# Scores of the first 512 queries: tiles of 128 queries of one head, the two heads on the upper and the lower 64 rows of the array

## The chip, the cores and the metric

One core of a Trainium2 chip runs the whole program. The metric is the device time of one execution in microseconds; the time given for a kernel is the median of several. TensorE (PE, with PEld for the loads of its weights), VectorE (DVE), ScalarE (ACT), GpSimd (POOL) and SyncE (SP, which issues the transfers) each run their own list of instructions and meet at semaphores.

## What is computed

```
scores = q @ k.T / sqrt(64), masked above the diagonal       # B=4, H=8, S=576, D=64
a      = exp(scores - rowmax);  a /= a.sum + 1e-9
local  = a @ v
phi(x) = max(x, 0) + exp(min(x, 0))
mem    = (phi(q) @ M_prev) / (phi(q) . z_prev + 1e-6)
x      = g * mem + (1 - g) * local,   g = sigmoid(beta) per head
h      = x @ w_in  -> piecewise square -> @ w_out            # 2304 tokens, 512 -> 2048 -> 512
out    = h @ w_in2 -> leaky max/min    -> @ w_out2
```

## The kernel before

**The two stages.** The first 285 us or so are the attention, worked in 16 pairs of heads (`PAIRS`). The two projections behind it are one long row of matmuls. The change touches the attention alone. Pairs 0 and 1 stand written out, pairs 2 to 13 are a loop with two pairs in its body, and pairs 14 and 15 stand written out again. In pairs 2 to 13 the engines also round one block of the first projection's weights: DVE makes `w_hi` (`round_weights`, line 508), and POOL makes `w_lo` from it (`split_weights`, line 278).

**The tiles of one pair.** Both heads' q and k are transposed on TensorE, so that head 0 lies on partitions 0 to 63 and head 1 on 64 to 127. Before the change there are nine tiles i = 0 to 8, each of 64 queries of both heads. Tile i meets 64(i+1) keys. Its weights are `q_diag[:, i, :]`, which holds one head's queries in the upper left quarter and the other's in the lower right, and zeros elsewhere. A fp32 matmul runs as two passes, and each pass loads its weights anew, so every product stands twice in the rows. A bf16 matmul `hide` (line 631) then adds the causal mask on the diagonal block of the tile. The scores lie in four PSUM banks, tile i in bank i mod 4.

**What happens to a tile.** DVE takes the minimum of the (negated) scores (`lows`, line 470), ACT makes the exponentials and their sum (`exps`, 313), DVE makes the reciprocal of the sums for a group of tiles (`guards` 481, `inverts` 486) and scales the tiles with it (`scales`, 492). The groups are tiles 0 to 3, then 4 and 5, then 6 and 7, then 8. TensorE turns the 128x128 blocks of the scaled tiles (`turn_prob`, 640: groups 0 to 2 hold the blocks of tiles 0 to 5, groups 3 to 6 those of tiles 6 to 8), ACT copies them to SBUF (`prT_out`, 324), and TensorE multiplies them with v (`values`, 659), the two heads at once on the left and the right 64 columns of the array. `memory` (649) adds the product of phi and M.

**Short names used below.** T0 to T6 are the seven `turn_prob` groups, S0 to S8 the score tiles, H a `hide` matmul, M the `memory` matmuls, Q and K the transposes of the next pair's q and k, V(half, j) the `values` matmuls, and "tails" the three transposes of 64 rows (605).

**The order.** It is written out by hand. TensorE in pair p: T0, S7, M, T1, Q, S8, T2, V(0,0), K, V(0,1), tails, transposes of phi, S0 to S2 of the next pair, V(0,2), T3, T4, S3, V(1,0), T5, S4, V(1,1), T6, S5, V(1,2), S6, V(1,3), V(1,4). T0 waits until tiles 0 to 3 are scaled, T1 until tiles 4 and 5 are. DVE: minima 6, group 4-5 scaled, minimum 7, the norm of phi, minimum 8, group 6-7 and tile 8 scaled, tails of q and k out of PSUM, minima 0 and 1 of the next pair, `phi` (447), minima 2 and 3, `round_weights`, minimum 4, group 0-3 scaled, minimum 5. POOL: phi times z (264), phi times the norm (270), min(q, 0) two pairs ahead (258), `w_lo` (278).

Of the kernel before, what the change touches and what calls it, by code (L numbers as in the profile page):

```python
# [21 lines left out]
P = 128  # L22
# [12 lines left out]
PROB_AT = [sum(P * (j // 2 + 1) for j in range(i)) for i in range(QT + 1)]  # L35

BLOCKS0 = [(j, i) for j in range(KT) for i in range(Q0) if i // 2 >= j]
BLOCKS1 = [(j, i) for j in range(KT) for i in range(Q0, QT) if i // 2 >= j]
GROUPS0 = [BLOCKS0[g:g + 4] for g in range(0, len(BLOCKS0), 4)]
GROUPS1 = [BLOCKS1[g:g + 4] for g in range(0, len(BLOCKS1), 4)]  # L40
NG0, NG1 = len(GROUPS0), len(GROUPS1)
NG = NG0 + NG1

# [20 lines left out]
def fused_kernel(nc, q, k, v, M_prev, z_prev, beta, w1_in, w1_out, w2_in, w2_out, alpha, out):  # L64
# [10 lines left out]
    with top:  # L75
# [20 lines left out]
        with ExitStack() as ctx:  # L96
# [11 lines left out]
            prob = sb("prob", [P, PROB_AT[QT]])  # L108
            prT0 = sb("prT0", [P, len(BLOCKS0), P])
            prT1 = sb("prT1", [P, len(BLOCKS1), P])  # L110
            q_diag = sb("q_diag", [P, QT, P])
# [19 lines left out]
            hide16 = sb("hide16", [P, D], BF16)  # L131
            beta_in = sb("beta_in", [P, H])
# [101 lines left out]
            def attend_gpsimd(pool):  # L234
# [15 lines left out]
                pool.tensor_copy(hide16[:], hide[:]).then_inc(s_const, 1)  # L250

# [46 lines left out]
            def attend_scalar(act):  # L298
# [4 lines left out]
                def exps(p, i):  # L303
                    act.wait_ge(s_low, QT * p + i + 1)
                    if i == 0:
                        act.wait_ge(s_zero, 2)
                        after(act, s_prT, NG * (p - 1) + NG0)
                    if i == Q0:
                        after(act, s_prT, NG * p)
                    n = D * (i + 1)  # L310
                    at = 512 * (i % 4)

                    act.activation(prob[:, PROB_AT[i]:PROB_AT[i] + n], score[:, at:at + n], ACT.Exp,  # L313
                                   bias=low[:, i:i + 1], scale=-1.0,
                                   accum_out=total[:, i:i + 1]).then_inc(s_exp, 1)

                def prT_out(p, g, bank):
                    half = g >= NG0
                    act.wait_ge(s_prT, NG * p + g + 1)
                    if g in (0, NG0):  # L320
                        after(act, s_av, 2 * (p - 1) + 1 + half)
                    at, dst = (4 * (g - NG0), prT1) if half else (4 * g, prT0)
                    n = len((GROUPS0 + GROUPS1)[g])
                    act.activation(dst[:, at:at + n, :].rearrange("p n q -> p (n q)"), turn[:, bank, 0:n * P],  # L324
                                   ACT.Copy).then_inc(s_prT_sb, 1)

                def q_out(p):
                    act.wait_ge(s_turned, 4 * p + 1)
                    for a in range(2):
                        h = slice(a * D, a * D + D)  # L330
                        ins = act.activation(q_diag[h, 0:QT - 1, h], q_bank[h, 0:MAIN].rearrange(
                            "d (i q) -> d i q", q=D), ACT.Copy, scale=-1.0 / D ** 0.5)
                    ins.then_inc(s_qkphi, 1)
# [74 lines left out]
            def attend_vector(dve):  # L408

                dve.memset(prT0[:, 0:4, :], 0.0).then_inc(s_warm, 1)  # L410
# [5 lines left out]
                for a in range(2):  # L416
                    rows, cols = slice(a * D, a * D + D), slice((1 - a) * D, (1 - a) * D + D)
                    for block in (q_diag[rows, :, cols], m_in[0][rows, cols], m_in[1][rows, cols]):
                        dve.memset(block, 0.0)
                for i in range(0, QT, 2):  # L420
                    ins = dve.memset(prob[:, PROB_AT[i + 1] - D:PROB_AT[i + 1]], 0.0)
                ins.then_inc(s_zero, 1)
# [44 lines left out]
                def lows(p, i):  # L467
                    dve.wait_ge(s_score, QT * p + i + 1)
                    at = 512 * (i % 4)
                    dve.tensor_reduce(low[:, i:i + 1], score[:, at:at + D * (i + 1)], AX.X,  # L470
                                      ALU.min).then_inc(s_low, 1)
# [16 lines left out]
                def scales(p, hp, group):  # L488
                    dve.wait_ge(s_inv, 2 * (len(INVERTED) * p + group) + 2)
                    for i in INVERTED[group]:  # L490
                        tile = prob[:, PROB_AT[i]:PROB_AT[i] + D * (i + 1)]
                        dve.tensor_scalar(tile, tile, total_inv[:, i:i + 1], rest2[:, bass.ds(hp, 1)],  # L492
                                          ALU.mult, ALU.mult).then_inc(s_scaled, 1)

                def tails_out(p, bank):
                    dve.wait_ge(s_turned, 4 * p + 3)
                    for a in range(2):
                        h = slice(a * D, a * D + D)
                        ins = dve.tensor_scalar(q_diag[h, QT - 1, h], turn[h, bank, 0:TAIL], -1.0 / D ** 0.5, None,
                                                ALU.mult)  # L500
# [72 lines left out]
            def attend_tensor(pe):  # L573

                pe.wait_ge(s_warm, 1)
                def warm():
                    pe.matmul(acc[:, 0, :], prT0[:, 0, :], prT0[:, 0:4, :].rearrange("p n q -> p (n q)"),
                              start=True, stop=True)
# [3 lines left out]
                pe.wait_ge(s_const, 7)  # L582
# [30 lines left out]
                def scores(p, *tiles):  # L613

                    for i in tiles:
                        if i == 0:
                            pe.wait_ge(s_qkphi, 3 * p + 2)

                        before = {0: QT * p, 2: QT * p - 2, 3: QT * p - 1, 4: QT * p + 1, 5: QT * p + 2,
                                  6: QT * p + 3, 7: QT * p + 4, 8: QT * p + 6}  # L620
                        if i in before:
                            after(pe, s_exp, before[i])
                        n = D * (i + 1)
                        at = 512 * (i % 4)
                        for lo, hi in ((0, min(n, 512)), (512, n)):
                            if lo < hi:
                                pe.matmul(score[:, at + lo:at + hi], q_diag[:, i, :], kT[:, lo:hi],  # L627
                                          start=True, stop=hi < n)
                    for i in tiles:
                        at = 512 * (i % 4) + D * i  # L630
                        pe.matmul(score[:, at:at + D], ident16[:], hide16[:],  # L631
                                  start=False, stop=True).then_inc(s_score, 1)

                def turn_prob(p, g, bank):
                    blocks = (GROUPS0 + GROUPS1)[g]
                    last_tile = max(i for _, i in blocks)
                    pe.wait_ge(s_scaled, QT * p + last_tile + 1)
                    for n, (j, i) in enumerate(blocks):
                        at = PROB_AT[i] + j * P
                        mm = pe.transpose(turn[:, bank, n * P:n * P + P], prob[:, at:at + P], ident[:])  # L640
# [10 lines left out]
                def values(par, half, j):  # L651

                    blocks, src = (BLOCKS1, prT1) if half else (BLOCKS0, prT0)
                    mine = [n for n, (jj, _) in enumerate(blocks) if jj == j]
                    first = blocks[mine[0]][1] - (Q0 if half else 0)
                    rows = slice(0, TAIL if j == KT - 1 else P)
                    last = j == max(jj for jj, _ in blocks)
                    for a in range(2):
                        mm = pe.matmul(acc[a * D:a * D + D, half, first * D:(first + len(mine)) * D],  # L659
                                       v_in[par][rows, j, a, :],  # L660
                                       src[rows, mine[0]:mine[-1] + 1, a * D:a * D + D],
                                       start=False, stop=last)
                    return mm

                def pair(n, par, last=False):
# [6 lines left out]
                    scores(p, 7)  # L672
# [3 lines left out]
                    turn_prob(p, 1, 1 - par)  # L676
                    if not last:
                        turn_q(n + par, 1 - par)
                    scores(p, 8)
# [12 lines left out]
                    else:  # L692
                        turn_tails(p + 1, 1 - par, 1 - par)
                        turn_phi(p + 1, par)
                        scores(p + 1, 0, 1, 2)
# [8 lines left out]
                    else:  # L704
                        scores(p + 1, 3)
# [3 lines left out]
                    if not last:  # L709
                        scores(p + 1, 4)  # L710
# [17 lines left out]
                for i in range(Q0):  # L728
                    scores(0, i)
                warm()  # L730
                scores(0, Q0)
# [331 lines left out]
```

## Time and profile before

| what | us |
|---|---|
| median of 3 runs (lowest, highest) | 1070.06 (1069.71, 1070.33) |
| the profiled execution | 1070.11 |
| span in the profile | 1068.3 |
| TensorE busy in the span | 1050.0 (98%) |
| VectorE busy | 504.8 (47%) |
| ScalarE busy | 376.9 (35%) |
| GpSimd busy | 296.8 (28%) |

The granted clock of TensorE is 1.0 of full speed (2.4 GHz) in the windows of the attention and its mean over the span is 1.00. In all rows times are microseconds from the start of the span unless marked ns. A busy share is an average over the attention and the projections, so what holds one stage has to be read from the timeline of that stage. The ends of matmuls are modelled: the distance from one group's start to the next one's start is the safer reading.

### The profile page before, as it was taken

The page shows a single profiled execution, that of the slowest core. Times are in us where ns is not written, and L with a number is a line of the kernel's source. Part 1 is how long each engine was busy: PE and PEld are TensorE (multiplying, and loading weights), DVE is VectorE, ACT ScalarE, POOL GpSimd, SP SyncE. Part 2 cuts the span into 40 slices and gives each one's busy share as a digit, 9 for nine tenths or more (in the row PEclk, how much of TensorE's full clock was granted, in tenths as well). Part 3 has the DMA queues.
Part 4 walks back from the last instruction along what each step waited for, and adds up shares of the span by engine and source line. Part 5 has one row for each costly group of instructions (what it writes and reads, how often), then busy time and mean ns, then how long its engine had stood idle before and what let it go on. Part 6 is the DMA issues. An engine that isn't in the chain of part 4 may idle for free.

```text
span 1068.3 us, 16242 instructions
## 1 busy us (share of the span) xinstructions
PE 1050.0 (98%) x5434; PEld 823.7 (77%) x5434; DVE 504.8 (47%) x977; ACT 376.9 (35%) x820; POOL 296.8 (28%) x230
## 2 busy tenths in 40 slices
PE   8999999999999999999999999999999999999998
PEld 4655565656788888888888899888888888888897
DVE  7788888887452322232322256752322322232332
ACT  5776676767422322332332233211211211211121
POOL 4244434442132122122222222322222222122222
PEclk9999999999999999999999999999999999999999
DMA  4243333331120000000000003310100100010010
GB/s 95 68 101 90 84 97 82 99 90 24 40 80 1 1 1 1 0 0 0 0 0 0 0 21 99 100 59 1 40 1 1 40 0 0 0 39 0 0 40 20
DMA packets 88614, 37.75 MB, mean 35 GB/s; under 512 B 63745, under 2 KB 82177, under 8 KB 88577
## 3 DMA queue, kind: packets, MB, share of 16 engines
q1 hardware_dynamic: 88576, 37.25, 12.8%
q8 instruction: 23, 0.38, 0.1%
q14 instruction: 15, 0.11, 0.0%
HBM read 32.52 MB, written 4.72 MB: 35 GB/s over the span
## 4 chain that ended last, share of the span: by engine, by line
PE 90%; DVE 4%; ACT 3%; issue 2%; SPq 0%; DMA 0%; ACTq 0%; DVEq 0%; POOL 0%
PE hid L824 37%; PE y L878 37%; PE score L627 5%; PE turn L640 4%; PE acc L659 3%; ACT prob L313 2%; DVE total_eps L481 2%; PE acc L649 1%; PE score L587 1%; DVE prob L492 1%; PE turn L587 1%; ACT prT L324 1%; PE turn L605 0%; DMA z_in<-in_z_prev 0%; DVE total_inv L486 0%
## 5 line engine op out<-in xcount | busy, mean ns | idle before, releaser
L953 POOL TENSOR_TENSOR g_lo<-g_raw,g_hi 128x512 fp32r<-128x512 f32 (+1 forms) x160 | 193.8, 1211 | 611.5 <-ACT g_hi L936 611.5
L936 ACT ACTIVATE g_hi<-g_raw 128x512 fp32r<-128x512 f32 (+1 forms) x160 | 94.6, 591 | 389.6 <-PE y L878 341.3
L824 PE MATMUL hid<-x_hi,w_hi 128*128 128x512 f32 (+1 forms) x480 | 176.8, 368 | 0.0
L824 PE MATMUL hid<-x_hi,w_lo 128*128 128x512 f32 (+1 forms) x480 | 176.6, 368 | 0.0
L824 PE MATMUL hid<-x_lo,w_hi 128*128 128x512 f32 (+1 forms) x480 | 176.6, 368 | 0.0
L989 DVE TENSOR_SCALAR part<-hid,alpha_in 128x512 f32<-128x512 f32 (+1 forms) x80 | 55.8, 697 | 240.2 <-PE hid L824 240.2
L983 DVE TENSOR_SCALAR part<-hid 128x512 f32<-128x512 f32 (+1 forms) x80 | 51.0, 637 | 183.7 <-PE hid L824 183.1
L930 ACT ACTIVATE part<-part,half_col 128x512 f32<-128x512 f32 (+1 forms) x80 | 54.7, 684 | 158.3 <-DVE part L983 158.0
L824 PEld LDWEIGHTS hid<-x_hi,w_hi 128*128 128x128 f32 x480 | 90.5, 189 | 15.5 <-ACT prob L313 0.2
L824 PEld LDWEIGHTS hid<-x_hi,w_lo 128*128 128x128 f32 x480 | 90.5, 189 | 15.1
L824 PEld LDWEIGHTS hid<-x_lo,w_hi 128*128 128x128 f32 x480 | 90.4, 188 | 15.2
L627 PE MATMUL score<-kphiT,q_diag 128*128 128x64 f32 (+7 forms) x320 | 100.7, 422 | 0.0
L313 ACT ACTIVATE prob<-score,low 128x64 f32<-128x64 f32 (+2 forms) x144 | 76.2, 532 | 58.3 <-DVE low L470 58.1
L878 PE MATMUL y<-g_hi,w_hi 128*128 128x512 f32 (+1 forms) x240 | 88.3, 368 | 0.0
L878 PE MATMUL y<-g_lo,w_hi 128*128 128x512 f32 (+1 forms) x240 | 88.3, 368 | 0.0
L878 PE MATMUL y<-g_hi,w_lo 128*128 128x512 f32 (+1 forms) x240 | 88.3, 368 | 0.0
L878 PE MATMUL y<-w_hi,g_hi 128*128 128x512 f32 x216 | 84.2, 390 | 0.0
L878 PE MATMUL y<-w_hi,g_lo 128*128 128x512 f32 x216 | 84.2, 390 | 0.0
L878 PE MATMUL y<-w_lo,g_hi 128*128 128x512 f32 x216 | 84.0, 389 | 0.0
L986 DVE TENSOR_TENSOR g_raw<-hid,part 128x512 f32<-128x512 f32 (+1 forms) x80 | 51.1, 639 | 66.4 <-ACT part L930 66.4
L492 DVE TENSOR_SCALAR prob<-prob,total_inv,rest 128x64 f32<-128x64 f32 (+2 forms) x144 | 77.1, 584 | 4.0 <-DVE total_inv L486 1.3
L470 DVE TENSOR_REDUCE low<-score 128x1 f32<-128x64 f32 (+2 forms) x144 | 67.5, 487 | 23.3 <-PE score L631 22.5
(100 smaller groups left out, 1695.6 us busy)
## 6 DMA issues: line engine op xcount, KB each, us to landing
w_stage<-in_moe_w_in SPq DMA_DIRECT2D x20, 256.0 KB, 2.8
w_stage<-in_moe_w_out SPq DMA_DIRECT2D x20, 256.0 KB, 3.0
q_in<-in_q SPq DMA_DIRECT2D x32, 128.0 KB, 2.4
k_in<-in_k SPq DMA_DIRECT2D x32, 128.0 KB, 2.4
v_in<-in_v SPq DMA_DIRECT2D x32, 128.0 KB, 2.4
out<-w_stage SPq DMA_DIRECT2D x4, 1024.0 KB, 4.2
w_raw<-in_moe_w_in SPq DMA_DIRECT2D x12, 256.0 KB, 2.8
w_raw<-in_moe_w_out SPq DMA_DIRECT2D x12, 256.0 KB, 2.9
```

The lines of the kernel that those rows point to most:

```text
L313: act.activation(prob[:, PROB_AT[i]:PROB_AT[i] + n], score[:, at:at + n], ACT.Exp, bias=low[:, i:i + 1], scale=-1.0, accum_out=total[:, i: ...
L470: dve.tensor_reduce(low[:, i:i + 1], score[:, at:at + D * (i + 1)], AX.X, ALU.min).then_inc(s_low, 1)
L492: dve.tensor_scalar(tile, tile, total_inv[:, i:i + 1], rest2[:, bass.ds(hp, 1)], ALU.mult, ALU.mult).then_inc(s_scaled, 1)
L627: pe.matmul(score[:, at + lo:at + hi], q_diag[:, i, :], kT[:, lo:hi], start=True, stop=hi < n)
L824: mm = pe.matmul(hid[:, f % RING, 0:size(b)], wgt[:, at], x[:, c, 0:size(b)], start=c == 0 and wgt is hi and x is x_hi, stop=c == KC - 1 a ...
L878: mm = pe.matmul(dst, left, right, start=f == 0 and k == 0, stop=f == FT - 1 and k == 2)
L930: act.activation(part[:, 0:t], part[:, 0:t], ACT.Square, bias=half_col[:, 0:1], scale=0.5).then_inc(s_square[0], 1)
L936: act.activation(g_hi[:, f % G_RING, 0:t], g_raw[:, f % 2, 0:t], ACT.Copy)\
L953: pool.tensor_tensor(g_lo[:, f % G_RING, 0:t], g_raw[:, f % 2, 0:t], g_hi[:, f % G_RING, 0:t].bitcast(F32), ALU.subtract)\
L983: dve.tensor_scalar(part[:, 0:t], h, -1.0, 1.0, ALU.max, ALU.min).then_inc(s_part[0], 1)
L986: dve.tensor_tensor(g_raw[:, f % 2, 0:t], h, part[:, 0:t], ALU.max).then_inc(s_g[0], 1)
L989: dve.tensor_scalar(part[:, 0:t], h, 0.0, alpha_in[:, f:f + 1], ALU.min, ALU.mult)\
```

## The change

Tiles 0 to 7 become tiles of 128 queries of one head: tile u = 2t + h holds queries 128t to 128t+127 of head h, against 128(t+1) keys. Tile 8 stays as it was, the last 64 queries of both heads against 576 keys, with `q_diag`. The weights of tile u are `qT[h, ...]` on 64 partitions, those of head 0 on the upper and those of head 1 on the lower 64 rows. The tiles are thus 128, 128, 256, 256, 384, 384, 512, 512 and 576 keys wide, where they were 64, 128, ... 576. The mask of tiles 0 to 7 is 128 wide. `q_out` on ACT becomes one copy where it was two. The blocks to be turned are as many as before (25), in groups of 4, 4, 4, 3, 3, 3, 4, where they were 4, 4, 4, 4, 4, 4, 1. On TensorE the scores are issued together: S0 to S3 where S0 to S2 stood, S4 and S5 behind T5, S6 and S7 behind V(1,2), and S8 goes ahead of Q; V(1,3) now waits for the copy of T6. The orders on ACT, DVE and POOL within a pair are the same.

```diff
+COLS = [P * (u // 2 + 1) for u in range(QT - 1)] + [S]
+EARLY_ROWS = [
+    [(2 * t + h, 0) for h in range(2) for t in (0, 1)],
+    [(2 * 2 + h, 0) for h in range(2)] + [(2 * 1 + h, 1) for h in range(2)],
+    [(2 * 2 + h, j) for h in range(2) for j in (1, 2)],
+]
...
                 def q_out(p):
-                    for a in range(2):
-                        h = slice(a * D, a * D + D)
-                        ins = act.activation(q_diag[h, 0:QT - 1, h], q_bank[h, 0:MAIN].rearrange(
-                            "d (i q) -> d i q", q=D), ACT.Copy, scale=-1.0 / D ** 0.5)
+                    act.activation(qT[:], q_bank, ACT.Copy, scale=-1.0 / D ** 0.5).then_inc(s_qkphi, 1)
...
 def scores(p, *tiles):
+                        if i < QT - 1:
+                            t, h = i // 2, slice(i % 2 * D, i % 2 * D + D)
+                            pe.matmul(score[:, at:at + COLS[i]], qT[h, t * P:t * P + P], kT[h, 0:COLS[i]],
+                                      start=True, stop=False)
+                        else:
+                            for lo, hi in ((0, MAIN), (MAIN, S)):
+                                pe.matmul(score[:, at + lo:at + hi], q_diag[:], kT[:, lo:hi],
+                                          start=True, stop=hi < S)
                     for i in tiles:
+                        if i < QT - 1:
+                            at = 512 * (i % 4) + P * (i // 2)
+                            pe.matmul(score[:, at:at + P], ident16[:], hide_full16[:],
+                                      start=False, stop=True).then_inc(s_score, 1)
...
 def pair(n, par, last=False):
                     turn_prob(p, 0, par)
-                    scores(p, 7)
                     memory(p, n, par, 0)
                     memory(p, n, par, 1)
                     after(pe, s_prT_sb, NG * p)
                     turn_prob(p, 1, 1 - par)
+                    scores(p, 8)
                     if not last:
                         turn_q(n + par, 1 - par)
-                    scores(p, 8)
...
-                        scores(p + 1, 0, 1, 2)
+                        scores(p + 1, 0, 1, 2, 3)
...
-                    else:
-                        scores(p + 1, 3)
...
                     turn_prob(p, 5, 1 - par)
-                        scores(p + 1, 4)
+                        scores(p + 1, 4, 5)
...
                     turn_prob(p, 6, par)
-                    if not last:
-                        scores(p + 1, 5)
                     pe.wait_ge(s_prT_sb, NG * p + 6)
                     values(par, 1, 2)
-                        scores(p + 1, 6)
+                        scores(p + 1, 6, 7)
+                    pe.wait_ge(s_prT_sb, NG * p + 7)
                     values(par, 1, 3)
-                    pe.wait_ge(s_prT_sb, NG * p + 7)
```

## Rows read from the trace of the kernel before

**Rows 1.** The page: busy time, share of the span and instructions of each engine.

```profile
PE 1050.0 (98%) x5434; PEld 823.7 (77%) x5434; DVE 504.8 (47%) x977; ACT 376.9 (35%) x820; POOL 296.8 (28%) x230
```

**Rows 2.** Windows: T0 of pair 1 to 2; of pair 2 to 14.

```profile
33.06:48.82 15.76, 15.76 (x109) 9.88 (x105) 11.57 (x35) 12.04 (x32) 4.78 (x3) 1.00 0.28 64
48.82:250.83 202.01, 191.46 (x1264) 118.01 (x1261) 175.74 (x419) 140.28 (x382) 84.31 (x48) 1.00 0.35 88
```

**Rows 3.** Timeline of TensorE, one pair: start, duration, what, [idle before <-releaser].

```profile
200.29 0.66 PE L640 MATMUL turn<-ident,prob 128*128 128x128 f32 x4 [0.86 <-DVE prob L492]
200.79 1.02 PE L627 MATMUL score<-kphiT,q_diag 128*128 128x512 f32 x2
201.65 0.19 PE L631 MATMUL score<-hide,ident 128*128 128x64 bf16 x1
201.68 1.22 PE L649 MATMUL acc<-kphiT,m_in 128*128 128x384 f32 x4
202.74 0.66 PE L640 MATMUL turn<-ident,prob 128*128 128x128 f32 x4
...
205.29 0.87 PE L659 MATMUL acc<-prT,v_in 128*64 128x384 f32 x4
206.09 0.66 PE L587 MATMUL score<-ident,k_in 128*128 128x128 f32 x4
...
207.37 0.22 PE L605 MATMUL turn<-ident,k_in 64*128 64x64 f32 x1
207.43 0.22 PE L605 MATMUL turn<-ident,phi 64*128 64x64 f32 x1
...
208.08 0.94 PE L627 MATMUL score<-kphiT,q_diag 128*128 128x64 f32 x6
208.85 0.25 PE L631 MATMUL score<-hide,ident 128*128 128x64 bf16 x3
...
210.76 0.19 PE L631 MATMUL score<-hide,ident 128*128 128x64 bf16 x1
210.89 0.55 PE L659 MATMUL acc<-prT,v_in 128*64 128x192 f32 x4
211.36 0.66 PE L640 MATMUL turn<-ident,prob 128*128 128x128 f32 x4
```

**Rows 4.** Timeline of VectorE in the same pair.

```profile
201.85 0.84 DVE L492 TENSOR_SCALAR prob<-prob,total_inv,rest 128x320 f32<-128x320 f32 x2
...
209.08 0.42 DVE L470 TENSOR_REDUCE low<-score 128x1 f32<-128x64 f32 x2
209.62 0.83 DVE L447 SCALAR_TENSOR_TENSOR phi<-q_in,expneg 128x640 f32<-128x640 f32 x1
...
210.99 0.42 DVE L470 TENSOR_REDUCE low<-score 128x1 f32<-128x256 f32 x1 [0.28 <-PE score L631]
211.34 0.68 DVE L508 CAST w_hi<-w_raw 128x1024 f32 x1
...
213.20 1.40 DVE L481 TENSOR_SCALAR total_eps<-total 128x4 f32<-128x4 f32 x1
...
214.96 2.03 DVE L492 TENSOR_SCALAR prob<-prob,total_inv,rest 128x64 f32<-128x64 f32 x4
```

**Rows 5.** Timeline of GpSimd in the same pair.

```profile
212.23 2.35 POOL L278 TENSOR_TENSOR w_lo<-w_raw,w_hi 128x1024 f32 x1 [4.12 <-DVE w_hi L508]
214.53 1.54 POOL L264 TENSOR_TENSOR expneg<-phi,z_in 128x640 f32<-128x640 f32 x1
```

**Rows 6.** Timeline of ScalarE in the same pair.

```profile
209.61 0.49 ACT L345 ACTIVATE xT<-acc 128x384 f32 x1
210.09 0.60 ACT L324 ACTIVATE prT<-turn 128x512 f32<-128x512 f32 x1
```

**Rows 7.** Groups by shape, first 470 us: count, busy us, mean ns, idle before.

```profile
L470 DVE TENSOR_REDUCE low<-score 128x1 f32<-128x128 f32 x16 | 4.5, 282 | 0.1
...
L470 DVE TENSOR_REDUCE low<-score 128x1 f32<-128x64 f32 x16 | 3.6, 225 | 3.5 <-PE score L631 3.2
```

More of the change, by code:

```diff
@@ L33 @@
 HIDE = 1e30
[L35 to L41, printed above, removed]
+TILES = QT // 2
+COLS = [P * (u // 2 + 1) for u in range(QT - 1)] + [S]
+PROB_AT = [P * sum(u // 2 + 1 for u in range(i)) for i in range(QT)]
+PROB_END = PROB_AT[QT - 1] + KT * P
+EARLY_ROWS = [
[3 more added lines that the diff above has]
+]
+NG0, NG1 = len(EARLY_ROWS), TILES
 NG = NG0 + NG1
+ROW = MAIN - W0 + TAIL
 T, DM, FF = B * S, H * D, 2048
@@ L417, in attend_vector @@
                     rows, cols = slice(a * D, a * D + D), slice((1 - a) * D, (1 - a) * D + D)
-                    for block in (q_diag[rows, :, cols], m_in[0][rows, cols], m_in[1][rows, cols]):
+                    for block in (q_diag[rows, cols], m_in[0][rows, cols], m_in[1][rows, cols]):
                         dve.memset(block, 0.0)
-                for i in range(0, QT, 2):
-                    ins = dve.memset(prob[:, PROB_AT[i + 1] - D:PROB_AT[i + 1]], 0.0)
-                ins.then_inc(s_zero, 1)
+                dve.memset(prob[:, PROB_END - (KT * P - S):PROB_END], 0.0).then_inc(s_zero, 1)
                 def first_negatives():
@@ L634, in turn_prob @@
[L634 to L640 removed]
+                        if i < QT - 1:
+                            t, h = i // 2, slice(i % 2 * D, i % 2 * D + D)
+                            pe.matmul(score[:, at:at + COLS[i]], qT[h, t * P:t * P + P], kT[h, 0:COLS[i]],
+                                      start=True, stop=False)
+                        else:
+                            for lo, hi in ((0, MAIN), (MAIN, S)):
+                                pe.matmul(score[:, at + lo:at + hi], q_diag[:], kT[:, lo:hi],
+                                          start=True, stop=hi < S)
@@ L651, in values @@
                 def values(par, half, j):
-                    blocks, src = (BLOCKS1, prT1) if half else (BLOCKS0, prT0)
-                    mine = [n for n, (jj, _) in enumerate(blocks) if jj == j]
-                    first = blocks[mine[0]][1] - (Q0 if half else 0)
                     rows = slice(0, TAIL if j == KT - 1 else P)
-                    last = j == max(jj for jj, _ in blocks)
                     for a in range(2):
[L659 to L662, printed above, removed]
+                        if half == 0:
+                            lo, hi = j * P, W0
+                            src = prT0[:, min(j, 1), a, 2 * (j // 2):3 - j % 2, :]
+                        elif j < KT - 1:
+                            lo, hi = 0, W1
+                            src = prT1[:, 2 * ROW * j + ROW * a:2 * ROW * j + ROW * a + ROW]
+                        else:
+                            lo, hi = W1 - TAIL, W1
+                            src = prT1[rows, 2 * ROW * j + TAIL * a:2 * ROW * j + TAIL * a + TAIL]
+                        mm = pe.matmul(acc[a * D:a * D + D, half, lo:hi], v_in[par][rows, j, a, :], src,
+                                       start=False, stop=j == (KT - 1 if half else Q0 // 2 - 1))
                     return mm
@@ L727, in attend_tensor @@
                 warm()
-                for i in range(Q0):
-                    scores(0, i)
+                scores(0, 0, 1, 2, 3)
+                scores(0, 4, 5)
                 warm()
-                scores(0, Q0)
+                scores(0, 6, 7)
                 turn_tails(0, 0, 0)
```

79 lines of the change are left out of this document (54 added, 25 removed).

## The prediction

> **What bounds the kernel now.** I read the page first: TensorE is busy 98% of the span [rows 1], which makes every saved matmul look like saved time. That is an average over attention and projections, so I took the attention by windows. From T0 of pair 1 to T0 of pair 2 (no weights to round) the window is 15.76 us long and TensorE is busy for 15.76 of it. From T0 of pair 2 to T0 of pair 14 it is 202.01 us, 16.83 a pair, with TensorE busy 191.46 and VectorE 175.74 [rows 2]. So in the twelve pairs that also round weights something other than TensorE costs 0.88 us a pair. The timeline shows where: T0 waits 0.86 us for the scaled tiles [rows 3].
>
> Going back from T0 at 217.04, which follows the end of the scaling (four instructions from 214.96 to 216.99): the first of them and the one before, `total_eps` over 4 columns with 1.40 us, are slow because POOL works. `total_eps` ends at 14.60 after 200 where `w_lo` ends at 14.58, and the scaling comes through after POOL's phi times z ends at 16.07 [rows 4, 5]. POOL's two instructions begin when DVE's `w_hi` (211.34) is done. `w_hi` stands behind the minimum of tile 3, which waited 0.28 us for TensorE's S3 [rows 4]. From there TensorE runs without a gap back to T1 at 202.74, and T1 waited for the scaling of tiles 4 and 5, which ended at 202.69 [rows 3, 4]. The loop is thus: T0 to T1 2.45 us (DVE), T1 to S3 seen at 210.96 8.2 us (TensorE), `w_hi` to the next T0 5.70 us (DVE and POOL). Only the middle part can be shortened by faster scores. I count each pair from T0 = 0 (200.29).
>
> **T0 to T1.** S7 and its H (0.86 + 0.03, from 200.79 to 201.68) leave this stretch for the pair before. T1 cannot follow: it needs tiles 4 and 5 scaled at 2.40, plus 0.03 because tile 4 is 384 instead of 320 wide. T1 starts at 2.48, and the 0.89 us that left turn into a wait. Gain here: none.
>
> **T1 to S0.** 208.08 - 202.74 = 5.34 us of matmuls, the same ones (S8 and Q only change places), no wait in them. New is a change of the array's partition ahead of S0. Its price is in the rows: between H and V(1,0) lie 0.13 us, between H and M 0.03, so 0.10; it is taken as 0.09. S0 starts at 7.91, where S0 starts at 7.79 now.
>
> **S0 to S3 on half the rows.** A pass costs 0.83 ns a column (S7: two passes of 512 in 0.86). No row shows two row halves at work. The nearest rows are the column halves of V(0,0): four passes of 384 columns in 0.80 us, where 1.28 would be needed one behind the other and 0.64 two by two [rows 3]. Less the 0.09 for the partition change, 0.05 or 0.07 are left for loading the second pass's weights. Bounds for four tiles: two by two, with loads hidden, 2 x (128 + 256) columns = 0.64 us; one behind the other 1.28. I take two by two with three reloads of 0.05, 0.80 us. Then 0.09 for the change back, H, and 0.19 until DVE sees it: 8.99. DVE sees S0 at 8.79 now (209.08); its own arrival moves to 8.88, by 0.03 from tile 4 and about 0.06 from tile 6 (512 instead of 448).
>
> **From the minima to `w_hi`.** Minimum 0 starts at 9.01. It is 128 wide (282 ns instead of 225 [rows 7]; from both, 1 ns a column), so `phi` starts between 9.4 and 9.6. From `phi` to `w_hi` DVE takes 211.34 - 209.62 = 1.72 us now [rows 4]; without the wait for S3 1.36, with tile 2 at 256 columns 1.43. `w_hi` starts at 10.83 to 11.03, against 11.05; I take 10.93, a gain of 0.12. From `w_hi` to T0 nothing gets shorter, the scaled tiles being wider by 64 columns twice (0.06). POOL covers tile 4's minimum and the sums: they need S4 at some 12.5 and have time until 14.1. **A pair of the loop: -0.06 us; twelve pairs: -0.7.**
>
> **The pairs without weights** (0, 1 and 14) are bound by TensorE, 15.76 us of it. The widths of the nine tiles add up to 2880 columns, 4.80 us in two passes, some 5.04 with the loads that narrow tiles cannot hide and a wait. After: 1280 columns for four pairs of halves and 576, 3.09, with five reloads and tile 8's short piece 3.40. Five more changes of partition add 0.47 (into and out of S0 to S3, S4 and S5; out of S6 and S7), eight masks twice as wide some 0.22 (0.03 each, bounds 0 to 0.06 [rows 3]). That is -0.95. Against it stand the wait ahead of T1 (0.93, with M for the same reason) and a new one ahead of V(1,0): S3 no longer stands between T4 and V(1,0), T4 ends at 10.3, and the copy of T3 on ACT, behind `x_out` (209.61, 210.09 [rows 6]), ends near 10.6; 0.33. Sum +0.3 a pair, 0.8 for three. Were both waits absent it would be -0.95, so the bounds of this term are -2.8 and, for halves one behind the other, +6.
>
> **The ends.** In the prologue wider minima and exponentials of tiles 2 and 3 delay T0 by 0.1. In pair 15 T6 has four blocks and a copy of 512 columns instead of one block and 128, and nothing of a next pair covers it: 0.45, bounds 0 and 0.7 (three more blocks at 0.11, 0.3 more for the copy). `q_out` becoming one copy, the two narrower memsets and POOL's three more constants are worth nothing, as TensorE waits for q's transfer by then. The projections do not change.
>
> **The sum.** -0.7 + 0.8 + 0.1 + 0.45 = +0.65. The profiled execution took 1070.11, practically the median of 1070.06; forecast 1070.7.
>
> **A rule against the change.** In V(0,0) the reload of 64 columns shows at 0.05 us, while in full-array passes none shows. The Trainium skill (TensorE: Matmul & The Clock Gate, part 3, the mechanism) states that a weight load overlaps a running matmul only when it goes to other row groups. On the full array this trace disagrees (two passes of 512 in 0.86, no load seen between them), in the halved columns it agrees; by it the halved rows, 128 columns wide, would show 0.107 a reload, an estimate from that page's 1.2 GHz, which is the first rival below.
>
> **The rivals.**
> *Reloads shown in full, or halves that overlap in part (slower).* Two 64-column loads show 0.05, so 128 columns would show 0.11 or more. The tails speak against it: on 64 rows and 128 columns they follow each other in 0.06 (207.37, 207.43 [rows 3]), though they are transposes. At 0.11 S0 to S3 costs 0.16 more, a loop pair goes from -0.06 to +0.10 (+1.2 in all), a pair without weights gets 0.54 (+1.6), the ends 0.6: 1073.5. At 0.16, or with three passes in the time of two, 1077. It decides from a reload of 0.09 on.
> *The halves don't overlap at all.* Then S0 to S3, S4 and S5, S6 and S7 take 2.1 us more, TensorE becomes the bound of all pairs at some 17.8: 12 x 0.95 + 3 x 2.0 + 0.6 = +18, 1088. For it: no row shows halved rows at once. Against it: the halved columns do overlap, in fp32.
> *DVE's chain gains its full wait (faster).* If reloads are hidden and `phi` follows the minima at 9.3, `w_hi` starts at 10.71: -0.28 for each of twelve pairs, the pairs without weights come out even, ends +0.5: 1067.2. If POOL's and DVE's overlap shifts in their favour too, some us less.
>
> **Chances.** Forecast 0.43 (own range 1068.5 to 1072), reload or part overlap 0.27, no overlap 0.12, faster 0.18. A change under 0.2% (2.1 us) is about what a measurement here can't tell from none; the forecast lies within it, the first two rivals above it, the last below it: faster 0.18, same 0.43, slower 0.39. The range takes all but the no-overlap case and the far tail of the faster one: 1067 to 1078.
>
> **What would show it.** T1 some 2.5 us behind T0 with a wait of some 0.7 us for `prob` ahead of it; the two first passes of S0 and S1 within 0.01 us of each other, S0 to S3 in 0.8 us; minimum 3 without a wait and `w_hi` 10.9 behind T0; `total_eps` still 1.2 to 1.4; TensorE's busy time lower by some 0.9 a pair and its waits higher by as much. I am wrong if TensorE has no wait ahead of T0 any more, if the first minimum waits past 9.2, or if POOL's work no longer stretches `total_eps` and the first scaling.

## The result, and the profile after

The changed kernel takes 1067.81 us (median of 15 runs, 1067.61 to 1069.69) against 1070.16 for the kernel before in the same sitting (15 runs). The ratio is 0.9980 with an interval of 0.9972 to 0.9988: 2.35 us faster, a little beyond what can be told from no change. The forecast was 1070.7, so the sign was wrong; the time lies inside the range given (1067 to 1078). The profiled execution took 1067.92 us, its span is 1066.1.

The busy row of the page, which answers to [rows 1]:

```profile
PE 1040.0 (98%) x5434; PEld 803.8 (75%) x5434; DVE 501.9 (47%) x973; ACT 370.5 (35%) x804; POOL 297.1 (28%) x233
```

TensorE works 10.0 us less and the span is 2.2 us shorter: three quarters of the saved work turned into waits. The windows tell in which pairs; they answer to [rows 2] (pair 1, pairs 2 to 13) and add pair 14:

```profile
33.77:48.86 15.09, 14.84 (x109) 8.65 (x106) 12.23 (x35) 11.53 (x31) 4.74 (x3) 1.00 0.29 67
48.86:248.21 199.35, 183.79 (x1264) 102.31 (x1261) 172.36 (x420) 135.93 (x370) 84.67 (x48) 1.00 0.36 89
...
248.21:264.61 16.40, 15.51 (x106) 8.75 (x106) 11.69 (x35) 12.63 (x34) 1.26 (x1) 1.00 0.16 22
```

Pair 1 is 15.09 us long (15.76 before), the twelve pairs with weights 199.35 (202.01), pair 14 16.40 (15.80). From the starts of T0 in both timelines, with the last line up to the 25th matmul of the first projection:

| stretch | before | after | difference | forecast |
|---|---|---|---|---|
| start to T0 of pair 0 | 15.70 | 16.06 | +0.36 | +0.1 |
| pair 0 | 17.37 | 17.70 | +0.33 | +0.3 |
| pair 1 | 15.76 | 15.09 | -0.67 | +0.3 |
| pair 2 | 16.71 | 15.67 | -1.04 | -0.06 |
| pairs 3 to 13 | 185.30 | 183.68 | -1.62 | -0.66 |
| pair 14 | 15.80 | 16.40 | +0.60 | +0.3 |
| T0 of pair 15 to the projection | 15.51 | 15.35 | -0.16 | +0.45 |
| sum | 282.15 | 279.96 | -2.19 | +0.65 (terms rounded) |

TensorE's timeline of a late pair (T0 at 198.19, same columns as [rows 3]) shows what became of the scores:

```profile
198.19 0.63 PE L662 MATMUL turn<-ident,prob 128*128 128x128 f32 x4 [0.40 <-DVE prob L509]
198.65 1.49 PE L686 MATMUL acc<-kphiT,m_in 128*128 128x384 f32 x4
200.58 0.66 PE L662 MATMUL turn<-ident,prob 128*128 128x128 f32 x4 [0.43 <-DVE prob L509]
...
206.01 0.93 PE L644 MATMUL score<-kphiT,qT 64*128 64x128 f32 x8
206.87 0.40 PE L653 MATMUL score<-hide_full,ident 128*128 128x128 bf16 x4
...
208.69 0.55 PE L701 MATMUL acc<-prT,v_in 128*64 128x192 f32 x4 [0.26 <-ACT prT L339]
...
209.65 0.92 PE L644 MATMUL score<-kphiT,qT 64*128 64x384 f32 x4
210.50 0.28 PE L653 MATMUL score<-hide_full,ident 128*128 128x128 bf16 x2
...
212.25 1.13 PE L644 MATMUL score<-kphiT,qT 64*128 64x512 f32 x4
213.31 0.28 PE L653 MATMUL score<-hide_full,ident 128*128 128x128 bf16 x2
...
214.72 0.66 PE L662 MATMUL turn<-ident,prob 128*128 128x128 f32 x4 [0.38 <-DVE prob L509]
```

T1 starts 2.39 after T0 and waits for `prob`; V(1,0) waits for the copy of T3; T0 still waits for the scaling. The halves do work at once: the first passes of S0 and S1 start 0.006 us apart in the trace, those of S4 and S5 0.007. S4 and S5, four passes of 384 columns, take 0.85 us to their H, where two by two makes 0.64; S6 and S7 take 1.06 against 0.85; S0 to S3 take 0.86 against 0.64. So a group costs its columns two by two and 0.21 or 0.22 us, whether it holds two tiles or four. The starts inside S0 to S3 say where about half of this goes: S0's second pass starts 0.213 behind its first, where 128 columns alone make 0.107, and every later pass starts without such a delay. VectorE's and GpSimd's timelines, which answer to [rows 4] and [rows 5]:

```profile
207.13 0.49 DVE L486 TENSOR_REDUCE low<-score 128x1 f32<-128x128 f32 x2
207.54 0.81 DVE L463 SCALAR_TENSOR_TENSOR phi<-q_in,expneg 128x640 f32<-128x640 f32 x1
208.27 0.74 DVE L486 TENSOR_REDUCE low<-score 128x1 f32<-128x256 f32 x2
208.94 0.68 DVE L525 CAST w_hi<-w_raw 128x1024 f32 x1
...
211.24 0.97 DVE L497 TENSOR_SCALAR total_eps<-total 128x4 f32<-128x4 f32 x1
...
209.82 2.35 POOL L292 TENSOR_TENSOR w_lo<-w_raw,w_hi 128x1024 f32 x1 [3.83 <-DVE w_hi L525]
212.14 1.53 POOL L278 TENSOR_TENSOR expneg<-phi,z_in 128x640 f32<-128x640 f32 x1
```

The wait for S3 is gone. `phi` starts 9.35 after T0 and `w_hi` 10.75, where they started at 9.33 and 11.05. `total_eps`, forecast at 1.2 to 1.4 us, takes 0.97: it starts later and comes through at 212.21, as `w_lo` ends at 212.17.

### The profile page after: what moved, and what is told of

The parts are those of the page before. It is cut to its first block, busy times and chain, and to the rows that moved or that the text cites. A ratio compares the mean times of both kernels' runs of the same rounds, so it can differ in the third digit from the quotient of the medians.

```text
span 1066.1 us, 16256 instructions
## 1 busy us (share of the span) xinstructions
PE 1040.0 (98%) x5434; PEld 803.8 (75%) x5434; DVE 501.9 (47%) x973; ACT 370.5 (35%) x804; POOL 297.1 (28%) x233
## 4 chain that ended last, share of the span: by engine, by line
PE 89%; DVE 5%; issue 3%; ACT 2%; SPq 0%; DMA 0%; DVEq 0%; ACTq 0%; POOL 0%
PE hid L859 37%; PE y L913 37%; PE acc L701 4%; PE turn L662 3%; PE score L644 3%; DVE prob L509 2%; PE score L648 2%; PE score L605 1%; DVE total_eps L497 1%; DVE low L486 1%; PE turn L605 1%; ACT prT L339 1%; PE score L653 1%; ACT prob L327 1%; DVE total_inv L502 0%
## 5 line engine op out<-in xcount | busy, mean ns | idle before, releaser
L327 ACT ACTIVATE prob<-score,low 128x128 f32<-128x128 f32 (+2 forms) x144 | 79.7, 556 | 40.3 <-DVE low L486 40.2
L509 DVE TENSOR_SCALAR prob<-prob,total_inv,rest 128x128 f32<-128x128 f32 (+2 forms) x144 | 82.2, 619 | 4.6 <-DVE total_inv L502 1.3
L486 DVE TENSOR_REDUCE low<-score 128x1 f32<-128x128 f32 (+2 forms) x144 | 70.0, 512 | 27.4 <-PE score L653 26.7
L662 PE MATMUL turn<-ident,prob 128*128 128x128 f32 x400 | 63.5, 283 | 12.4 <-DVE prob L509 11.8
```

Source lines behind the costliest of these rows:

```text
L486: dve.tensor_reduce(low[:, i:i + 1], score[:, at:at + COLS[i]], AX.X, ALU.min).then_inc(s_low, 1)
L509: dve.tensor_scalar(tile, tile, total_inv[:, i:i + 1], share, ALU.mult, ALU.mult).then_inc(s_scaled, 1)
L662: return pe.transpose(dst, prob[:, at:at + P], ident[:])
```

## The experiments

Four theories were on trial: (a) in the pairs with weights, `w_hi`'s start and POOL's two instructions set the period; (b) pairs 1 and 2 gained because VectorE was ahead there; (c) the waits ahead of T1 and V(1,0) eat TensorE's saved work; (d) the gain needs the halves to overlap. The length of a pair is the distance of two T0; the time of a kernel is the median of its runs.

### Is VectorE's lead what pairs 1 and 2 gained by?

In pair 1 of the changed kernel T1 does not wait at all (TensorE's timeline, then VectorE's scaling of tiles 0 to 3, then the scaling of tiles 4 and 5 in pair 1 of the kernel before, whose T0 is at 33.06):

```profile
33.77 0.66 PE L662 MATMUL turn<-ident,prob 128*128 128x128 f32 x4
...
35.23 0.60 PE L662 MATMUL turn<-ident,prob 128*128 128x128 f32 x4
```

```profile
31.14 1.25 DVE L509 TENSOR_SCALAR prob<-prob,total_inv,rest 128x128 f32<-128x128 f32 x4
```

```profile
33.37 0.84 DVE L492 TENSOR_SCALAR prob<-prob,total_inv,rest 128x320 f32<-128x320 f32 x2
```

The tiles 0 to 3 are scaled at 32.39, 1.37 before T0 (1.32 in the kernel before), where in the loop T0 follows the scaling by 0.06 to 0.15. So tiles 4 and 5 are scaled in time as well, 1.19 behind T0 where the loop has 2.33, and T1 starts at 1.46 instead of 2.39. The kernel before has them at 1.15 in its pair 1. Two kernels take the lead away by giving pairs 0 and 1 a weight block to round and split too (block 0 again): `lead_before` on the kernel before, `lead_after` on the changed one. The calls change on each engine like this, and with them the block numbers and the counts that are waited for (not shown):

```diff
-                pair(0, 0, weights=False)
-                pair(0, 1, weights=False)
+                pair(0, 0)
+                pair(0, 1)
```

> The kernel before; pairs 0 and 1 also round and split weight block 0, as pair 2 does anyway, so that DVE has no lead when pair 2 begins. Pair 1 becomes as long as the loop's pairs, 16.8 instead of 15.76, pair 0 some tenths longer: 1071.5 to 1072.5.

> The changed kernel with the same additional weight blocks in pairs 0 and 1. Theory 'most of the gain is one stretch of TensorE's saved time in pairs 1 and 2, where DVE is ahead': it goes when the lead goes, T1 waits in pair 1 as well, and the distance to the kernel before with the same addition shrinks from -2.3 us to between -0.3 and -1.0. Rival 'the gain lies in the loop, evenly': it stays -2.3.

Measured: 1071.78 and 1070.92, ratios to the kernel before 1.0018 (1.0009 to 1.0027) and 1.0010 (1.0001 to 1.0019). The distance between the two forms shrinks from 2.35 to 0.86 us. The profiled execution of `lead_after` took 1072.84; the excess lies ahead of T0 of pair 0, which comes at 17.86. Windows of pairs 1 and 2, first of `lead_before`:

```profile
33.62:50.22 16.60, 15.87 (x105) 9.80 (x106) 14.57 (x36) 11.70 (x32) 7.13 (x4) 1.00 0.36 92
50.22:67.17 16.95, 16.05 (x106) 9.84 (x106) 14.78 (x36) 11.70 (x32) 7.02 (x4) 1.00 0.35 90
```

then of `lead_after`, and T1 of its pairs 1 and 2 from TensorE's timeline:

```profile
35.99:52.46 16.47, 15.32 (x105) 8.49 (x105) 14.38 (x36) 11.42 (x31) 7.05 (x4) 1.00 0.38 93
52.46:69.37 16.91, 15.37 (x105) 8.54 (x106) 14.53 (x36) 11.41 (x31) 7.06 (x4) 1.00 0.36 91
```

```profile
38.47 0.63 PE L665 MATMUL turn<-ident,prob 128*128 128x128 f32 x4 [0.53 <-ACT prT L348]
...
55.12 0.66 PE L665 MATMUL turn<-ident,prob 128*128 128x128 f32 x4 [0.61 <-DVE prob L511]
```

The two pairs now differ by 0.13 and 0.04 us (together 0.17, against 1.71 with the lead), and T1 stands at 2.48 and 2.66 with a wait. In pair 1 the scaling of tiles 4 and 5 ends at 38.33 and the copy of T0's blocks, which T1 also needs, at 38.39. Theory (b) holds.

### Do the halves overlap?

`one_tile` issues the scores one tile at a time, each with its mask behind it; S4 to S7 and the prologue are split in the same way.

```diff
-                        scores(p + 1, 0, 1, 2, 3)
+                        scores(p + 1, 0)
+                        scores(p + 1, 1)
+                        scores(p + 1, 2)
+                        scores(p + 1, 3)
...
```

> The changed kernel with scores issued one tile at a time, each with its mask behind it, so that the upper and the lower rows of the array never work at once. Passes then follow one another: S0 to S7 take 2.1 us more, and six more changes of partition and five more first reloads add 1.1 to 1.6; TensorE bounds each pair at 18.3 to 19.5 instead of 16.7, 1095 to 1115. If the halves did not overlap in the changed kernel, or their overlap were worth nothing, it would stay near 1070.

Measured: 1108.42, ratio 1.0359 (1.0340 to 1.0378). TensorE's timeline, S4 and S5:

```profile
204.90 0.91 PE L644 MATMUL score<-kphiT,qT 64*128 64x384 f32 x2
205.75 0.23 PE L653 MATMUL score<-hide_full,ident 128*128 128x128 bf16 x1
205.91 0.91 PE L644 MATMUL score<-kphiT,qT 64*128 64x384 f32 x2
206.75 0.23 PE L653 MATMUL score<-hide_full,ident 128*128 128x128 bf16 x1
206.91 0.55 PE L701 MATMUL acc<-prT,v_in 128*64 128x192 f32 x4
```

One tile alone takes 0.85 us to its H, as long as both together in the changed kernel, with the same 0.21 beyond its columns. S4 and S5 with their masks take 2.01 instead of 1.06. The tile pairs are thus worth some 40 us. Of the 0.95 that S4 and S5 lose, 0.64 is overlap (two passes of 384 columns) and the rest is what the second group costs; the run's total does not part the two.

### The order of issue without the halves

`move_only` keeps the tiles of the kernel before and issues them in the changed kernel's order.

```diff
                     turn_prob(p, 0, par)
-                    scores(p, 7)
...
                     turn_prob(p, 1, 1 - par)
+                    scores(p, 8)
...
-                        scores(p + 1, 0, 1, 2)
+                        scores(p + 1, 0, 1, 2, 3)
...
-                        scores(p + 1, 4)
+                        scores(p + 1, 4, 5)
...
-                        scores(p + 1, 6)
+                        scores(p + 1, 6, 7)
```

> The kernel before, tiles of 64 queries of both heads, with the order of issue of the changed kernel (S0 to S3 together, S4 and S5 behind T5, S6 and S7 behind V(1,2), S8 ahead of Q). Theory 'the gain in pairs 1 and 2 is TensorE's saved time through the halves': it is absent, pair 1 takes 15.9 to 16.1 (a new wait of 0.3 ahead of V(1,0)), the loop's pairs 16.7 to 17.0: 1070 to 1073. Rival 'the new order is what gains': 1068.

Measured: 1071.90, ratio 1.0021 (1.0012 to 1.0030): the order alone costs 1.9 us, and the halves bring some 4 on top of it. S0 to S3 in TensorE's timeline, and the window of nine loop pairs:

```profile
208.73 1.37 PE L627 MATMUL score<-kphiT,q_diag 128*128 128x64 f32 x8
```

```profile
83.25:234.98 151.73, 144.33 (x949) 90.41 (x945) 120.95 (x316) 106.41 (x289) 63.16 (x36) 1.00 0.36 89
```

S0 to S3 take 1.21 us to their H (at 209.94), 0.35 longer than as halves. The loop is as long as before (16.86 a pair); the loss lies in pair 0 (18.31), pair 1 (16.15) and pair 14 (16.83). Two stretches got shorter: pair 2 (16.23 for 16.71) and what follows T0 of pair 15 (14.66 for 15.51). So 0.48 of pair 2's 1.04 comes with the order of issue, T1 being 1.47 behind T0 here too, and not with the halves.

### Is `w_hi` what the loop waits for?

`whi_early_before` and `whi_early_after` round the weights ahead of minimum 0. The edit is the same in both:

```diff
+                        if weights:
+                            round_weights(p - 2)
                         lows(p + 1, 0)
...
                         lows(p + 1, 3)
-                        if weights:
-                            round_weights(p - 2)
```

> The kernel before, with DVE's rounding of a weight block (w_hi) moved ahead of minimum 0 of the next pair. Theory 'DVE and POOL set the loop': POOL's w_lo and phi times z then end before the sums and the scaling of tiles 0 to 3, total_eps falls from 1.4 us to 0.2, the first scaling from 1.2 to 0.3, and TensorE becomes the bound of pairs 2 to 13 at 15.8 to 16.0 instead of 16.83: some 10 us faster, 1060. Rival 'TensorE sets the loop already': no change, 1070.

> The changed kernel with the same move of w_hi. Theory 'DVE and POOL set the loop': now TensorE's shorter work counts in every pair, 15.1 to 15.4 us a pair as pair 1 shows (15.09): 1050 to 1053, and the distance to the kernel before with the same move grows from 2.3 us to 7 to 9. Rival 'the change is worth 2.3 us whatever the bound': 1058.

Measured: 1061.79, ratio 0.9924 (0.9910 to 0.9937), and 1063.86, ratio 0.9945 (0.9932 to 0.9959). The loop does hang on `w_hi` (16.12 and 16.32 a pair on the kernel before), but on the changed kernel 1050 to 1053 was expected. VectorE and GpSimd of that run show what came in between; in `whi_early_before` it is the same, with 3.01 us for `phi`:

```profile
205.35 0.68 DVE L525 CAST w_hi<-w_raw 128x1024 f32 x1
...
206.35 2.93 DVE L463 SCALAR_TENSOR_TENSOR phi<-q_in,expneg 128x640 f32<-128x640 f32 x1
...
206.24 2.35 POOL L292 TENSOR_TENSOR w_lo<-w_raw,w_hi 128x1024 f32 x1 [1.81 <-DVE w_hi L525]
```

`phi`, 0.81 us otherwise, starts 0.11 behind `w_lo` and takes 2.93; minima 2 and 3 stand behind it. TensorE's waits ahead of T1 (0.43 and 0.61 us) stay as well. By the Trainium skill (SBUF — State Buffer, Who interferes with whom) a VectorE instruction with two SBUF inputs contends with a GpSimd one that reads SBUF, whichever starts first keeps the port for its whole length, and `tensor_reduce` never contends; the traces agree: `phi` takes 2.93 against 0.81 us, and in `phi_first_after_s8` below four minima take 1.14 us while `w_lo` runs. The next runs order VectorE's list by it.

### Other orders on VectorE

`dve_order_before` and `dve_order_after` put `w_hi` first and `phi` behind minimum 3. `dve_order_after_s8` also issues S8 ahead of T1, where TensorE waits.

```diff
+                        if weights:
+                            round_weights(p - 2)
                         lows(p + 1, 0)
                         lows(p + 1, 1)
+                        lows(p + 1, 2)
+                        lows(p + 1, 3)
                         if two_ahead:
                             make_phi(p + 2, par)
-                        lows(p + 1, 2)
-                        lows(p + 1, 3)
-                        if weights:
-                            round_weights(p - 2)
```

> The kernel before with two moves on DVE: w_hi ahead of minimum 0, and phi behind minimum 3. The earlier run with w_hi alone moved the stretch by POOL's w_lo from the sums and scaling to phi (2.9 us instead of 0.8) and the minima behind it; with phi behind the minima it should delay nothing that TensorE waits for. Theory 'DVE and POOL set the loop': TensorE becomes the bound, 15.8 to 16.0 a pair, 1059 to 1060. Rival 'the stretch costs the same wherever it falls': 1062, as with w_hi alone.

> The changed kernel with the same two moves. If TensorE's saved time counts as soon as DVE leads, T1 waits little and a pair takes 15.1 to 15.5 us (pair 1: 15.09): 1051 to 1055, 6 to 8 us below the kernel before with the same moves. Rival 'the waits ahead of T1 and V(1,0) that the new order of issue brings eat the saved time in any case': 16.0 or more a pair, 1060 to 1062, no distance between the two.

> The same, and S8 is issued ahead of T1 instead of behind it, where TensorE waits for tiles 4 and 5. If DVE still sets T1, this covers its wait: 0.5 us a pair less than without, down to 15.1. If T1 does not wait any more, it changes only pairs 0 and 14: 0.5 to 1.5 us in all.

Measured: 1058.35 (ratio 0.9890, 0.9875 to 0.9905), 1060.19 (0.9910, 0.9895 to 0.9925) and 1058.02 (0.9888, 0.9873 to 0.9903). The old tiles are now no slower than the new: the loop pairs of `dve_order_after` take 15.75 and 16.28, those of `dve_order_before` 15.78 and 16.00. On the changed kernel the 1051 to 1055 of the expectation missed and its rival came. With 0.9 us less work a pair TensorE waits ahead of T1 for VectorE's scaling (0.43 and 0.61 us) and ahead of V(1,0) for ScalarE's copy (0.25 and 0.33). T1 in two neighbouring pairs of `dve_order_after`, 2.06 and 2.53 behind T0:

```profile
194.72 0.66 PE L662 MATMUL turn<-ident,prob 128*128 128x128 f32 x4 [0.43 <-DVE prob L509]
...
210.94 0.66 PE L662 MATMUL turn<-ident,prob 128*128 128x128 f32 x4 [0.61 <-DVE prob L509]
```

and T0 of a pair of `dve_order_after_s8`, where T1 no longer waits:

```profile
191.43 0.63 PE L662 MATMUL turn<-ident,prob 128*128 128x128 f32 x4 [0.23 <-DVE prob L509]
```

S8 ahead of T1 saves 2.2 us in all, but none of it in the loop: its pairs take 15.93 and 16.09, the same mean, as the wait has moved from T1 to T0. The saving lies mainly in pair 0 (17.05 for 17.70) and pair 14 (15.67 for 16.39). So theory (c) is right about where the saved work goes, and not about the cause in this loop: VectorE's scaling still sets it, ahead of T1 or of T0. `phi` still falls into `w_lo` and takes 2.27 us here, 1.57 in `dve_order_before`, which is an advantage for the old tiles that this comparison does not remove.

`s8_first` is the changed kernel with S8 issued ahead of T1 and nothing else:

```diff
                     memory(p, n, par, 1)
+                    scores(p, 8)
                     after(pe, s_prT_sb, NG * p)
                     turn_prob(p, 1, 1 - par)
-                    scores(p, 8)
```

> The changed kernel with S8 issued ahead of T1 and nothing else. Theory 'in pairs 3 to 13 DVE and POOL set the loop, so TensorE's wait ahead of T1 (0.75 us) costs nothing there': the loop's pairs stay within 0.1 of 16.53 and 16.89; pairs 0 and 14, bound by TensorE, gain 0.6 each, the end 0.2: 1066.2 to 1066.8. Rival 'the wait ahead of T1 is lost time in each pair': 0.5 x 14 less, 1061.

Measured: 1063.41, ratio 0.9938 (0.9925 to 0.9952), 3 us below what was expected. Its timeline, pair with T0 at 195.57, TensorE's S0 and VectorE's first minima and `w_hi`:

```profile
202.74 0.93 PE L644 MATMUL score<-kphiT,qT 64*128 64x128 f32 x8
...
204.29 0.48 DVE L486 TENSOR_REDUCE low<-score 128x1 f32<-128x128 f32 x2
...
206.09 0.68 DVE L525 CAST w_hi<-w_raw 128x1024 f32 x1
```

S0 starts at 7.17 instead of 7.82, minimum 0 at 8.72 instead of 8.94, `w_hi` at 10.52 instead of 10.75, and the loop pairs take 16.31 and 16.56 instead of 16.53 and 16.89. In the changed kernel minimum 0 thus still waited 0.22 us for S0, so T1's wait was on the loop's path, which the expectation had left out. Of the 4.40 us, 2.75 lie in pairs 3 to 13, the rest mainly in pairs 0 and 14.

### `phi` ahead of `w_lo`

The last two put `w_hi`, then `phi`, then the minima, so that `phi` may take the port first: `phi_first_before` on the kernel before, `phi_first_after_s8` on the changed one with S8 ahead of T1.

```diff
+                        if weights:
+                            round_weights(p - 2)
+                        if two_ahead:
+                            make_phi(p + 2, par)
                         lows(p + 1, 0)
                         lows(p + 1, 1)
-                        if two_ahead:
-                            make_phi(p + 2, par)
                         lows(p + 1, 2)
                         lows(p + 1, 3)
-                        if weights:
-                            round_weights(p - 2)
```

> The kernel before, DVE's order: tails, w_hi, phi, then the minima. phi begins before POOL's w_lo and so is not stretched, and POOL's times z comes before the sums. TensorE is the bound of all pairs, 15.76 to 15.95, but the minima stand 1.3 us later and S3 to S5 may wait for the exponentials: 1057 to 1059 (with phi behind minimum 3: 1058.35).

> The changed kernel with this order on DVE and S8 ahead of T1. If the waits of the changed order (T1 for the scaling, V(1,0) for the copy) and POOL are what held it at 15.9 to 16.1 a pair with phi behind minimum 3, a pair takes 15.2 to 15.6 and the whole 1050 to 1054, below the kernel before with the same order by 4 to 7. Rival 'the changed kernel cannot get under the old one's 15.8 a pair, as its own waits move along': 1057 to 1058.

Measured: 1074.84 (its profiled execution 1072.17), ratio 1.0047 (1.0033 to 1.0060), where 1057 to 1059 was expected, and 1053.37, ratio 0.9848 (0.9835 to 0.9862), as expected. First VectorE, GpSimd and ScalarE of `phi_first_before`:

```profile
143.21 0.68 DVE L508 CAST w_hi<-w_raw 128x1024 f32 x1
144.31 2.83 DVE L447 SCALAR_TENSOR_TENSOR phi<-q_in,expneg 128x640 f32<-128x640 f32 x1 [0.42 <-ACT expneg L301]
...
144.10 2.37 POOL L278 TENSOR_TENSOR w_lo<-w_raw,w_hi 128x1024 f32 x1 [1.81 <-DVE w_hi L508]
...
143.46 0.73 ACT L301 ACTIVATE expneg<-expneg 128x640 f32<-128x640 f32 x1
```

then of `phi_first_after_s8`, and its window of nine loop pairs:

```profile
149.85 0.68 DVE L525 CAST w_hi<-w_raw 128x1024 f32 x1
150.45 0.82 DVE L463 SCALAR_TENSOR_TENSOR phi<-q_in,expneg 128x640 f32<-128x640 f32 x1
151.19 1.14 DVE L486 TENSOR_REDUCE low<-score 128x1 f32<-128x128 f32 x4
...
150.74 2.73 POOL L292 TENSOR_TENSOR w_lo<-w_raw,w_hi 128x1024 f32 x1 [1.81 <-DVE w_hi L525]
...
149.01 0.73 ACT L315 ACTIVATE expneg<-expneg 128x640 f32<-128x640 f32 x1
```

```profile
78.86:219.38 140.52, 137.00 (x950) 79.48 (x946) 122.31 (x317) 103.19 (x279) 66.94 (x36) 1.00 0.38 97
```

In the first, `phi` waits for its exponential, which ends at 144.19, and comes 0.21 behind `w_lo`: 2.83 us, with all minima behind it, and S4 then waits 1.06 us for the exponentials; the pair takes 17.16 us. The same trace holds the opposite case. In two of the twelve pairs `phi` and `w_lo` start within 0.005 us of each other and `phi` comes through first; here is one of them, VectorE's and GpSimd's line:

```profile
161.47 0.82 DVE L447 SCALAR_TENSOR_TENSOR phi<-q_in,expneg 128x640 f32<-128x640 f32 x1 [0.22 <-ACT expneg L301]
...
161.47 3.04 POOL L278 TENSOR_TENSOR w_lo<-w_raw,w_hi 128x1024 f32 x1 [1.81 <-DVE w_hi L508]
```

These two pairs take 15.76 us, the other ten 17.04 to 17.37. With the code, the tiles and the run the same, which of the two goes first is alone worth some 1.4 us a pair. It may also be why the profiled execution is 2.7 us below the median, but only this one was traced.

In `phi_first_after_s8` the exponential is ready at 149.74, before `w_hi` ends; `phi` starts 0.29 ahead of `w_lo`, keeps its 0.82, and `w_lo` pays 0.38 instead (2.73). The loop pairs take 15.61 us in the mean with TensorE busy 97% of it; its waits for VectorE ahead of T0 and T1 are gone, and the one ahead of V(1,0) is left (0.25 and 0.33 us). This kernel beats both: 16.7 us below the kernel before, 14.4 below the changed one (1067.81). The fastest kernel with the old tiles is `dve_order_before` at 1058.35; whether `phi` can be brought ahead of `w_lo` in every pair there was not tried.

## Why the prediction was wrong

**Wrong: a wait of the loop was applied where VectorE leads.** The forecast was +0.65 and the traces gave -2.19. "The wait ahead of T1 (0.93)" was worked out in a loop pair, where it is right (T1 at 2.39 and 2.65), and put into the pairs without weights and silently into pair 2. It holds in pair 0 (T1 at 4.02, 3.99 before) and in pair 14. In pairs 1 and 2 tiles 4 and 5 are scaled 1.19 and 1.36 behind T0 instead of 2.33, so T1 starts at 1.46. The trace of the kernel before had this already, 1.15 in its pair 1, but the rows were read in a loop pair only. Pair 1 came at -0.67 for +0.3, and pair 2, counted as a loop pair at -0.06, at -1.04, with `w_hi` at 9.78 for 10.97. That is 1.95 of the 2.84 us between forecast and profile, and `lead_after`, where the gain of both pairs shrinks from 1.71 to 0.17, shows the cause. Of pair 2's gain 0.48 comes with the order of issue alone (`move_only`), by the same lead.

**Mis-sized: minima to `w_hi`.** The chain was right, the times were put too late and the gain too small. Minimum 0 started at 8.94 (forecast 9.01), `phi` at 9.35 (9.4 to 9.6), `w_hi` at 10.75 in one loop pair and 11.01 in the next, gains of 0.29 and 0.21 where 0.12 was taken. From `w_hi` to T0 came +0.07 and +0.16 for +0.06. Eleven pairs gave -1.62 for -0.66. The +0.16 stands in every second pair, where T0 follows the scaling by 0.15 instead of 0.06; what makes this difference stays open.

**Mis-sized: the ends.** The prologue came at +0.36 for +0.1, but T0 of pair 0 lies anywhere from 15.56 to 16.41 in the four traces that share the prologue of the kernel before, so this difference is not clear of noise. The last pair gave -0.16 for +0.45: the wider T6 and its copy cost some 0.42 as forecast, but S7 leaves the stretch between T0 and T1, and there, with VectorE ahead (T0 0.78 behind the scaling), T1 came at 1.85 instead of 2.43. It is the same mistake as in pair 1, and `move_only`, with T1 at 1.54, bears it out: its end is 0.85 us shorter without the wider T6.

**Pair 14** came at +0.60 for +0.3. T1's wait and V(1,0)'s are there (0.53 and 0.25 in the trace), as this pair follows a loop pair. Of the other 0.3, the trace shows 0.26 between S4 and S5: S5's first pass starts at 259.99, 0.26 behind S4's where the loop has 0.007, as the exponential of tile 1 ends at 259.94. ScalarE comes to it late because it first rounds a block of `xT` for the projection (0.62 us), which no loop pair does. A term for it was missing; no run takes the rounding away.

**Right.** T0 to T1 gains nothing in the loop. The change of partition costs 0.09: T1 to S0 takes 5.43 for 5.34. The Trainium skill (TensorEngine Tiling, Key Properties) says that a change of tiling mode drains the engine; these 0.09 us agree with that. S0 to S3 with the change back took 0.86 for the forecast 0.89, and TensorE's work in pair 1 fell by 0.92 (15.76 to 14.84) for 0.95. V(1,0) waits as forecast, and `total_eps` and the first scaling are still held by POOL. One slip of the sum changed nothing: three pairs at +0.3 are +0.9 and not +0.8.

**The rule weighed ahead of the prediction.** In the rows a group of halves pays 0.21 or 0.22 us beyond its columns: 0.10 for the change back and one reload of 0.106, which stands between the first two passes of a half. S0 to S3, where each half takes four sets of weights one after the other, pay it once. By the Trainium skill (TensorE: Matmul & The Clock Gate, part 3, the mechanism) each of three reloads on the same rows would show, an estimate of 1.06 for S0 to S3 (0.64, 0.10 and three times 0.107); the trace has 0.86, so it bears the rule out for the first reload of a group only.

**The rivals.** Reloads in full and halves without overlap fall by the rows of S0 to S3, the latter also by S0 and S1 starting together. `one_tile`, at 1108, is no test of the latter's price (1088), as it pays for more groups too. "DVE's chain gains its full wait" is nearest in time (1067.2) and right about `phi` and `w_hi` (9.3 and 10.71), but it gave the pairs without weights as even and every loop pair -0.28, and had no term for the lead: it comes out near partly by its sum.

## What to carry to other kernels

Before a wait is counted in every turn of a loop, ask for each turn which engine leads; the turns behind a lighter stretch answer otherwise. The trace of the kernel before can answer this for every turn. When TensorE's work shrinks off the path, the gain shows up as waits. Filling such a wait helps only where it is on the path: S8 ahead of T1 moved the wait to T0 in `dve_order_after_s8` and left the loop as long as it was. It took the order of VectorE's list with it, `phi` ahead of POOL's `w_lo`, to get 14.4 us below the changed kernel, where the tiles alone had brought 2.35.

## What was not expected of the hardware

- The cost of a group of row halves does not grow with its tiles: 0.21 us for one tile of 384 columns, for two, and 0.22 for four tiles.
- The order of two starts sets the length of a VectorE instruction: `phi` takes 0.82 us when it starts 0.29 ahead of POOL's `w_lo` and 2.83 when 0.21 behind it. Within one trace of `phi_first_before` two pairs have starts 0.005 us apart and `phi` at 0.82, and three others starts 0.006 to 0.011 apart and `phi` at 3.03. The kernel with the late one is 4.8 us slower than the kernel before; the one with the early one, which also has the new tiles and S8 ahead of T1, is 16.7 us faster.
- An instruction over 4 columns, `total_eps`, takes 0.37 (`move_only`) to 1.41 us where POOL works, and ends each time within 0.03 us of POOL's `w_lo` or its phi times z; it takes 0.17 in `whi_early_after`, where both of POOL's instructions end ahead of it. Its length says only how early it was issued.
